# TensorE's attention steps 4 to 13 written out instead of a loop over pairs of steps

## The edit

In TensorE's program the loop over pairs of steps is replaced by a Python loop, so that steps 4 to 13 are emitted one after the other. The order of matmuls and the waits stay; step numbers in the waits' thresholds, which came from the loop's register, are constants.

```diff
             for it in range(4):
                 iteration(it, it % 2, None, it == 0)
-            with pe.Fori(2, UNITS // 2 - 1) as g:
-                for par in range(2):
-                    iteration(2 * g + par, par, g - 2)
+            for it in range(4, UNITS - 2):
+                iteration(it, it % 2, it // 2 - 2)
             for it in range(UNITS - 2, UNITS + 2):
                 iteration(it, it % 2, it // 2 - 2)
```

## The computation

```python
p_packed = sm_attn(p, k, v)                 # (8, 8, 32, 64)
out      = sm_attn(q, p_packed, p_packed)   # (8, 8, 576, 64)
x        = out as (4608, 512)
e        = argmax(x @ w_gate)               # one of 8 experts for each token
y        = gate * relu(x @ w1[e]) @ w2[e]   # 512 -> 1024 -> 512
g        = s * relu(y @ w_in) ** 2 + b      # 512 -> 2048
result   = g @ w_out                        # 2048 -> 512
```

## The kernel as it stood

| what | value |
|---|---|
| time, median of 3 runs | 1471.31 us (1468.21 to 1471.38) |
| the profiled execution: its time, its span | 1466.22 us, 1464.5 us |
| granted TensorE clock, mean over the span | 0.977 |
| PE busy | 1405.3 us (96%), 9900 matmuls |
| DVE, ACT, POOL busy | 658.7, 558.0, 438.6 us |
| instruction queues | 74 packets with 1.21 MB, 22 packets with 0.18 MB |
| attention: first and last start of the key scores (L705) | 13.1 us, 145.7 us |

### One profiled run, no edit

How to read it: one execution, slowest core, us unless ns; L and a number is a source line. 1 busy time by engine, 2 the same in 40 slices (tenths; PEclk the granted TensorE clock), 3 DMA queues, 4 the chain that set the end, 5 groups by cost and what they waited for, 6 DMA issues and landing times.

```text
span 1464.5 us, 27950 instructions
## 1 busy us (share of the span) xinstructions
PE 1405.3 (96%) x9900; PEld 1201.0 (82%) x9901; DVE 658.7 (45%) x1259; ACT 558.0 (38%) x1149; POOL 438.6 (30%) x335
## 2 busy tenths in 40 slices
PE   6888589999999999998999999999999999999998
PEld 5666468888888888886889999999999989899997
DVE  3788831111111111114574555646555464655644
ACT  5567123333333333334443343433334334333322
POOL 0146576959577987710001010010101001010101
PEclk9899599999999999999999999999999999999999
DMA  9699354535453553543766565655656566565651
GB/s 297 201 296 296 104 161 162 156 123 159 137 180 119 184 180 116 165 186 101 242 217 217 178 225 167 207 194 187 223 169 230 164 204 204 185 225 158 214 166 74
DMA packets 81808, 270.00 MB, mean 184 GB/s; under 512 B 9136, under 2 KB 23472, under 8 KB 71472
## 3 DMA queue, kind: packets, MB, share of 16 engines
q1 hardware_dynamic: 61904, 211.61, 45.5%
q0 software_dynamic: 7104, 33.60, 6.0%
q10 hardware_dynamic: 12704, 23.41, 5.3%
HBM read 222.64 MB, written 45.94 MB: 183 GB/s over the span
## 4 chain that ended last, share of the span: by engine, by line
PE 92%; DVE 3%; DMA 2%; issue 2%; ACT 1%; ACTq 0%; POOL 0%; SPq 0%; DVEq 0%
PE psum L830 19%; PE psum L832 19%; PE psum L831 19%; PE psum L916 8%; PE psum L918 8%; PE psum L917 8%; PE psum L878 2%; PE psum L665 2%; PE psum L839 1%; PE psum L907 1%; DMA q_sb<-in_q_dram 1%; PE psum L767 1%; PE psum L726 1%; PE psum L705 1%; PE psum L780 1%
## 5 line engine op out<-in xcount | busy, mean ns | idle before, releaser
L916 PE MATMUL psum<-y_combinations,w_in_pairs 128*128 128x256 f32 x1008 | 283.9, 282 | 2.0 <-DVE r_relu L1654 1.1
L918 PE MATMUL psum<-y_combinations,w_in_pairs 128*128 128x256 f32 x1008 | 283.4, 281 | 0.0
L917 PE MATMUL psum<-y_combinations,w_in_pairs 128*128 128x256 f32 x1008 | 283.1, 281 | 0.0
L638 POOL DMA_INDIRECT out_dram<-weights_raw,out_row_of_y x36 | 34.6, 962 | 800.6 <-ACT weights_raw L1258 792.1
L830 PE MATMUL psum<-weights_split,gT 128*128 128x512 f32 x576 | 229.2, 398 | 0.7 <-DVE gT L1668 0.7
L831 PE MATMUL psum<-weights_split,gT 128*128 128x512 f32 x576 | 226.1, 393 | 0.0
L832 PE MATMUL psum<-weights_split,gT 128*128 128x512 f32 x576 | 225.8, 392 | 0.0
L916 PEld LDWEIGHTS psum<-y_combinations,w_in_pairs 128*128 128x128 f32 x1008 | 191.1, 190 | 8.4 <-issue 1.3
L917 PEld LDWEIGHTS psum<-y_combinations,w_in_pairs 128*128 128x128 f32 x1008 | 191.2, 190 | 5.8
L918 PEld LDWEIGHTS psum<-y_combinations,w_in_pairs 128*128 128x128 f32 x1008 | 191.2, 190 | 0.0
L1509 DVE TENSOR_TENSOR hT_lo<-psum,hT_hi 128x512 fp32r<-128x512 f32 x78 | 50.2, 686 | 258.7 <-ACT hT_hi L1131 258.0
(11 more groups left out here) (230 smaller groups left out, 2161.5 us busy)
## 6 DMA issues: line engine op xcount, KB each, us to landing
w_in_pairs<-w_in_combinations SPq DMA_DIRECT2D x72, 1280.0 KB, 5.9
w_in_pairs<-w_in_combinations SPq DMA_DIRECT2D x72, 512.0 KB, 4.2
weights_raw<-in_moe_w_dram SPq DMA_DIRECT2D x64, 512.0 KB, 4.1
w_in_combinations<-w_in_combinations_sb POOLq DMA_DIRECT2D x8, 1792.0 KB, 6.8
y_sorted<-y_slot ACTq DMA_DIRECT2D x39, 256.5 KB, 3.7
x_slot<-x_by_expert ACTq DMA_DIRECT2D x38, 257.0 KB, 2.8
k_sb<-in_k_dram SPq DMA_DIRECT2D x16, 576.0 KB, 6.8
q_sb<-in_q_dram SPq DMA_DIRECT2D x16, 576.0 KB, 8.6
```

Of the source, the lines that this page charges most:

```text
L638: nc.gpsimd.indirect_dma_start(out, bass.IndirectOffsetOnAxis(ap=out_row[:, t:t + 1], axis=0), osb(i), None).then_inc(out_done, 16)
L916: nc.tensor.matmul(dst, ring[:, slot, a_, 0, k_, :], ops[:, 0, b_, k_, :], start=opens, stop=False, skip_group_check=not first_)
L917: nc.tensor.matmul(dst, ring[:, slot, a_, 0, k_, :], ops[:, 1, b_, k_, :], start=False, stop=False, skip_group_check=not first_)
L918: done_ = nc.tensor.matmul(dst, ring[:, slot, a_, 1, k_, :], ops[:, 0, b_, k_, :], start=False, stop=closes, skip_group_check=not first_)
```

## Measured

Slower: a run takes 0.93% more time than it did.

The changed kernel takes 1487.07 us (median of 4 runs, 1482.68 to 1491.83), against 1471.0 us (1468.21 to 1471.38, 4 runs) before. The ratio is 1.0093, with a 95% interval of 1.0069 to 1.0118: slower, by 10 to 17 us.

A forecast was written before the change was run, and what follows sets the result against it. From 44 to 146 us TensorE, the DVE and ACT chain and the DMA engines all ran near their limits, none holding throughout. 3.2 + 3 - 0.5 - 2 = 3.7 us over 1471.3 gave 1475 us, range 1466 to 1485.

The forecast's parts named there:

- The direction and the mechanism: Attention on TensorE: code met for the first time stalls inside matmul groups; slower by over 0.3% given chance 0.42.
- four stalls as late code: First loop pass and just after it: 0.34, 1.60, 0.97 and 1.09 us, 4.0 us over ten first-time steps.
- the strongest way to the other side: Stalls belong to entering and leaving the loop; they and 3 us vanish, 1464 us; faster by over 0.3%: chance 0.18.
- the price of a step's code: Eight more steps of attention code fetched once: 0.4 us of stalls each, 3.2 us in all.
- one more fall of the clock: In attention after a stall, as in step 5: one more likely, costing about 3 us.
- What is hidden: Part of the added time disappears in TensorE's waits for ACT's pkx: about 2 us.
- The step back to the loop's top: Jump between passes, seen as 0.18 us before step 10, nothing before step 12; removal credited 0.5 us in all.

## Review

### Why the kernel became slower, and where the prediction fell short

**The main cause.** Attention on TensorE has some 22 KB of code a step. In the loop the code of two steps is brought in once and used five times, with no packet on q8 from 70 to 140 us; written out, ten steps' code is brought in, 11 more packets of 16 KB. A part comes late, and TensorE stands still in the middle of a group of matmuls until it is there: each of the seven such stalls ends 2.1 to 2.8 us after a code packet began. Up to the key scores of the last unit TensorE's idle times that no semaphore explains sum to 16.15 us, against 2.1 us with the loop, and those scores begin 20.4 us later. With the register thresholds kept and only the repetition taken away (a loop of one pass), the kernel took 1485.62 us against 1472.55 us, 13 of the 16 us, which is the whole loss within the intervals. With half as much new code it took 1478.04 and 1479.26 us, half of the loss.

**The direction and the mechanism were right.** I had read four stalls as late code, 0.34 and 1.60 us in the loop's first pass and 0.97 and 1.09 us behind the loop, since the later passes had none. For three of them that holds. The fourth does not: the 1.09 us stand ahead of all 48 matmuls of a mix, where the program waits, and the same mix has 1.18 us in front of it in the changed kernel, and 1.09 us in both kernels with small loads. The line of the changed kernel:

```profile
177.16 2.21 PE L767 MATMUL psum<-pkx,a2T 32*96 32x73 f32 x48 [1.18 <-issue]
```

The rival that I had named as the strongest way to the other side, that the stalls belong to entering and leaving the loop, is refuted: without the loop they did not vanish but grew by 14.0 us.

**The term that was mis-sized is the price of a step's code.** I spread 4.0 us of stalls over ten first-time steps, got 0.4 us a step and 3.2 us for eight (2.9 us and 0.3 us a step without the fourth). The measured rise is 14.0 us, or 1.75 us a step. Steps 0 to 3 had shown no stall, and averaging them in diluted the price; the changed kernel has a stall of 2.27 us in step 2 too, so that they are free of stalls isn't a property of those steps. The steps at issue run while the data loads hold the DMA engines, but that is the smaller part of it. With the loads of k and q cut to a ninth, the straight code still had 11.2 us of stalls and the loop kernel 0.55 us, a rise of 10.6 instead of 14.0 us. So cutting the loads took a quarter of the stalls away. Busy DMA engines aren't needed for what is left: with the loads cut TensorE still stalled for 1.94 us in the mix of the values, and for one microsecond of it the DMA engines moved nothing at all. That mix and the mix of the packs use up 192 instructions in about 2.1 us. With small loads the written-out kernel took 8.0 us more than the loop instead of 16, less by half, since there a microsecond of stalls also cost less.

**The clock was under-counted.** I allowed for one more fall of the clock, at 3 us. In the kernel before, the granted clock is 1.00 in the window from 100 to 120 us and 0.50 in that from 160 to 180 us. If it takes these two values alone, a window of 20 us has 2 x 20 x (1 - clock) us at half clock: 23 us from 20 to 140 us before, 48 us from 20 to 160 us after, estimates from the windows. In the kernel before, step 5 ran at the low clock and took 3.1 us more than a step at full clock, for some 9 us of it (0.50 from 54.6 to 63.6 us); at that rate 25 us more are about 8.5 us, an estimate. Most of the stalls have the low clock behind them: in the changed kernel it is 0.50 from 40 to 46.5, 88 to 94, 118.5 to 128.5 and 152.6 to 160 us, and stalls end at 37.91, 86.81, 119.58 and 153.60 us. Behind the one that ends at 98.04 us it is 1.00 up to 118 us, and in the kernel before it is 0.50 from 77.5 to 80.5 us without such a stall. With 21 us of idle time put into the loop by instructions that do nothing, and no more code packets than before, the kernel lost 29 us, 1.4 us for each microsecond (1.3 if 1.3 us more of late code in the loop's first pass are counted). In the pair with small loads the clock stayed at 1.00 from 40 to 120 us, and 10.6 us more of stalls cost 7.5 us, 0.7 us for each.

**What is hidden was somewhat larger.** TensorE's waits for ACT's scaled packs fell from 3.2 to 1.6 us, and its wait for q from 2.0 to 0.3 us: 3.3 us where I had put 2. The corrected sum is 14.0 + 8.5 - 3.3 = 19 us, against 20.4 us between the two traces.

**The step back to the loop's top is cheap.** I gave 0.5 us for it, from 0.18 us of idle time at one top. With small loads 0.18 and 0.20 us stand at two of the loop's four jumps back and nothing at the others, and 0.18 us also stand before a step where there is no jump (step 13 of the kernel with a body of four steps). So a jump costs 0.20 us at most, and perhaps nothing that shows. Nothing that was removed could pay for what was added.

**The time and the range.** I predicted 1475 us with a range up to 1485 us; the median is 1487.07 us, 2 us outside. The median of the kernel before was between 1470.9 and 1473.5 us when it was measured again, and its single runs between 1464.5 and 1480.2 us. The size of the miss, a loss of 16 us for a forecast of 4, is beyond that spread.

**What stays open.** Why a block comes too late wasn't tried: the traces show when its packet is on the queue, not when it was called for. Nor is it known why nine other packets came without a stall. Moving the code by some 4 KB (64 increments of 61 bytes) moved the stalls and left their sum at 15.5 us, so where blocks begin doesn't explain the sum. A loop begun two steps earlier, with less new code than before, took 1468.28 us against 1470.89 us, and the interval includes no change.

### What to carry to other kernels

Here, on an engine that uses up 192 small instructions in about 2.1 us, the loop saved more than its jumps cost: 1.6 to 2.0 us for each step of 22 KB (13 and 16 us for eight) against 0.2 us at most for a jump. To price writing a loop out, look for idle times in the middle of a group that are ended by "issue" and for instruction packets that begin 2 to 3 us ahead of their ends; leave out those ahead of a whole group, where the program may wait. Take their sum from code met for the first time at the same load of the DMA engines, without averaging over quiet stretches. Then multiply by what an idle microsecond costs there (0.7 where the clock held, 1.4 where it fell).

### What the runs showed of the hardware

- A loop body of four steps, about 90 KB of TensorE's code at 22 KB a step, was not brought in again for its second pass: q8 has no packet from 88 to 123 us.
- A semaphore increment on TensorE that nobody waits on isn't free: 64 of them ahead of the first transpositions delayed the first key scores by 6.3 us, 98 ns each, and bursts of 30 stopped the matmuls for 4.1 to 4.2 us, some 140 ns each. 800 of them, spread over ten steps, cost 73 us, 91 ns each, with the granted clock at 0.58.
- In the written-out kernel with small loads TensorE stood still inside a group from 74.95 to 76.89 us, though a code packet had begun before 74.5 us and the DMA share from 75 to 76 us was 0.00.
